# Fewer, larger attention loads, later down-weight loads and a shorter run of zero matmuls

## The diff under test

The loads of `raw` of a unit are issued in 2 parts in place of 4, those of `values` in 1 in place of 2, and those of the first 64 rows of `half_values` in 2 in place of 4; the counts that the semaphores wait for follow. The two loads of down weights, which stood in the fifth and sixth unit's loads, stand behind the loads of all units. Ahead of the second group of scores TensorE multiplies zeros once in place of three times.

```diff
-    RAW_PARTS = [(i * QK // 4, (i + 1) * QK // 4) for i in range(4)]
-    RAW_LANDED, V_LANDED = 16 * len(RAW_PARTS), 16 * 7
+    RAW_PARTS = [(0, QK // 2), (QK // 2, QK)]
+    RAW_LANDED, V_LANDED = 16 * len(RAW_PARTS), 16 * 4
...
-                for lo in range(0, NB, NB // 2):
-                    part = slice(lo, lo + NB // 2)
-                    sp.dma_start(values[n % 2][:, part, :], blocks[:, part, :]).then_inc(v_loaded[n % 2], 16)
+                sp.dma_start(values[n % 2][:, :, :], blocks).then_inc(v_loaded[n % 2], 16)
                 sp.dma_start(half_values[n % 2][HALF:TAIL, :, :], halves[HALF:TAIL, :, :]).then_inc(v_loaded[n % 2], 16)
-                for lo in range(0, 2 * NB, NB // 2):
-                    part = slice(lo, lo + NB // 2)
+                for lo in (0, NB):
+                    part = slice(lo, lo + NB)
                     sp.dma_start(half_values[n % 2][0:HALF, part, :], halves[0:HALF, part, :]).then_inc(v_loaded[n % 2], 16)
...
                 load_raw(n)
                 if n in (2, 3):
                     load_up(0, n - 2)
-                elif n in (4, 5):
-                    load_down(0, n - 4)
                 load_values(n)
+            for p in range(2):
+                load_down(0, p)
...
-                        keep_warm((6, 3, 0)[i // 2])
+                        keep_warm((6, 1, 0)[i // 2])
```

## The computation

```python
def attn(q, k, v):
    scores = scale * q @ k.T                       # kept: key < n_sink, or 0 <= query - key < window
    a = softmax(where(keep, scores, -1e9))
    return a @ v
def moe(x):   h = x @ w_in;   return (h * clip(h + 3, 0, 6) / 6) @ w_out
def moe2(x):  h = x @ w_in2;  return (h / (1 + exp(-1.702 * h))) @ w_out2
out = moe2(moe(tokens_by_features(attn(q, k, v))))
```

## The kernel as it stood

| what | value |
|---|---|
| median of 3 runs | 595.17 us |
| profiled execution, its own time | 596.08 us |
| span in that profile | 594.2 us |
| TensorE busy | 586.7 us (99%) |
| VectorE busy | 406.3 us (68%) |
| ScalarE busy | 271.0 us (46%) |
| GpSimd busy | 163.4 us (28%) |
| data moved | 121.47 MB, mean 204 GB/s |

### Profiler output for the unedited kernel

How to read it: one execution, slowest core, us unless ns; L and a number is a source line. 1 busy time by engine, 2 the same in 40 slices (tenths; PEclk the granted TensorE clock), 3 DMA queues, 4 the chain that set the end, 5 groups by cost and what they waited for, 6 DMA issues and landing times.

```text
span 594.2 us, 12672 instructions
## 1 busy us (share of the span) xinstructions
PE 586.7 (99%) x4825; PEld 528.2 (89%) x4825; DVE 406.3 (68%) x816; ACT 271.0 (46%) x599; POOL 163.4 (28%) x167
## 2 busy tenths in 40 slices
PE   9999999999999999999999999999999999999997
PEld 7888889989899898998989899898998989899896
DVE  7799977689985556764565986899655566645543
ACT  6789865646552323433134664465322134322322
POOL 1235335789600000000003788892000000000000
PEclk9999999999999999999999999999999999999999
DMA  8777672767964635445351587688548354465601
GB/s 230 224 196 207 183 299 80 306 235 272 407 243 138 230 128 192 180 146 225 124 216 66 197 297 285 215 323 316 191 140 302 126 211 162 157 214 194 233 15 71
DMA packets 23116, 121.47 MB, mean 204 GB/s; under 512 B 2816, under 2 KB 11264, under 8 KB 16928
## 3 DMA queue, kind: packets, MB, share of 16 engines
q1 hardware_dynamic: 22640, 120.52, 57.1%
q10 hardware_dynamic: 432, 0.39, 0.2%
HBM read 88.39 MB, written 32.51 MB: 203 GB/s over the span
## 4 chain that ended last, share of the span: by engine, by line
PE 88%; DVE 4%; issue 2%; ACT 2%; SPq 1%; POOL 1%; DMA 1%; DVEq 0%; ACTq 0%; POOLq 0%
PE psum L1042 12%; PE psum L1044 12%; PE psum L1043 12%; PE psum L1083 7%; PE psum L1082 7%; PE psum L1084 7%; PE psum L1077 6%; PE psum L1078 6%; PE psum L1079 6%; PE psum L963 2%; PE psum L1005 2%; PE psum L980 1%; PE psum L981 1%; DVE gated L903 1%; PE psum L990 1%
## 5 line engine op out<-in xcount | busy, mean ns | idle before, releaser
L1042 PE MATMUL psum<-x_split,up_split 128*128 128x256 f32 x672 | 190.6, 284 | 0.4 <-POOL up_split L540 0.4
L1044 PE MATMUL psum<-x_split,up_split 128*128 128x256 f32 x672 | 190.1, 283 | 0.0
L1043 PE MATMUL psum<-x_split,up_split 128*128 128x256 f32 x672 | 190.1, 283 | 0.0
L1042 PEld LDWEIGHTS psum<-x_split,up_split 128*128 128x128 f32 x672 | 128.8, 192 | 3.7 <-POOL up_split L540 1.7
L1043 PEld LDWEIGHTS psum<-x_split,up_split 128*128 128x128 f32 x672 | 128.8, 192 | 1.6
L1044 PEld LDWEIGHTS psum<-x_split,up_split 128*128 128x128 f32 x672 | 128.8, 192 | 0.0
L540 POOL TENSOR_TENSOR up_split<-up_raw,up_split 128x512 fp32r<-128x512 f32 (+1 forms) x32 | 38.2, 1211 | 185.5 <-ACT up_split L624 185.5
L885 DVE TENSOR_TENSOR hidden<-psum,hidden 128x512 f32<-128x512 f32 x48 | 32.9, 686 | 77.7 <-PE psum L1044 77.7
L683 ACT ACTIVATE gated<-hidden,one_half 128x512 f32<-128x512 f32 x48 | 32.4, 717 | 99.2 <-DVE hidden L896 99.2
L1077 PE MATMUL psum<-gated_split,down_split 128*128 128x512 f32 x192 | 75.0, 391 | 0.0
L1078 PE MATMUL psum<-gated_split,down_split 128*128 128x512 f32 x192 | 75.0, 391 | 0.0
(11 more groups left out here) (89 smaller groups left out, 1005.4 us busy)
## 6 DMA issues: line engine op xcount, KB each, us to landing
up_split<-kept_up SPq DMA_DIRECT2D x32, 1792.0 KB, 7.4
kept_up<-up_split SPq DMA_DIRECT2D x16, 1792.0 KB, 8.6
up_raw<-w SPq DMA_DIRECT2D x16, 512.0 KB, 4.6
down_raw<-w SPq DMA_DIRECT2D x16, 512.0 KB, 9.3
raw<-qk SPq DMA_DIRECT2D x28, 195.5 KB, 3.4
values<-v_keys SPq DMA_DIRECT2D x16, 192.0 KB
half_values<-v_halves SPq DMA_DIRECT2D x32, 96.0 KB
out<-y_stage SPq DMA_DIRECT2D x12, 256.0 KB, 8.6
```

The source lines that it names most:

```text
L1042: pe.matmul(product_at(q), w_high, x_high, start=d == 0, stop=False)
L1043: pe.matmul(product_at(q), w_high, x_low, start=False, stop=False)
L1044: last = pe.matmul(product_at(q), w_low, x_high, start=False, stop=d == 1)
```

## Expected

The prediction took attention, the first 80 us, to be bound by a chain of waits almost wholly through TensorE. Its sum was 595.2 - 0.6 (zeros) - 0.9 (loads) = 593.7 us, range 592.5 to 595.2.

## Measured

New time over old: 1.0101, so slower.

The changed kernel takes 601.5 us (median of 10 executions, 597.06 to 603.23), the kernel before 595.07 us (594.55 to 596.74 in 10). The ratio is 1.0101, with a 95% interval of 1.0079 to 1.0123: about 6 us slower. The execution that was profiled took 602.34 us, its span is 600.3 us.

The account below looks back on a forecast made before the run.

Parts of the forecast that it names:

- TensorE waits 0.87 us for the fifth unit's raw block, and with fewer issues this disappears.: Loads in attention: fewer issues let the fifth unit's raw block be issued some 3 us earlier, saving 0.9 us.
- The 2.39 us that the prediction read for issuing two loads of values: SyncE in attention: a unit's values issue in 2.39 and 2.39 us, the next raw block behind them in 2.67 us.
- The strongest way to the other side: Start of attention: less filler keeps TensorE slow longer, costing about 2.5 us, ending near 596.5 us; chance of slower 0.11.
- The zeros: Ahead of the second group of scores: cutting two of three zero matmuls saves 1.0 us at most, net 0.6 us.
- The down weights and the stages behind: Down weights leave mid-attention but still come before use; matrix stages behind, bound by TensorE, should only shift.
- both gains of this prediction: In attention: 0.6 us from fewer zeros at the start, 0.9 us from the vanished wait for the fifth unit's raw.

Follow-up runs that it names:

- all loads paced: Changed kernel, second unit's values held until its raw landed, and from the third unit raw held until the values issued before it landed: 599.79 us, ratio 1.0063.
- first loads paced: Changed kernel with SyncE waiting for raw of the second unit to land before issuing that unit's values: 600.63 us, ratio 1.0082.

## Looking back

### Why the prediction was wrong

The changed kernel was forecast at 593.7 us and took 601.5 us against 595.07 us. The main cause is the merging of the loads: with 6 issues a unit alone, the old zeros and the old place of the down weights, the kernel took 602.22 us beside 596.11 us, a ratio of 1.0086, which is the whole loss within the intervals. In the profiled execution of the changed kernel it acts through two stops of TensorE in attention, above all one for late instructions, and through the clock behind them.

**"TensorE waits 0.87 us for the fifth unit's raw block, and with fewer issues this disappears."** The wait is gone, and between the twelfth and thirteenth of the 24 pairs of attention steps the changed kernel gains 0.88 us. But this is not shown to be the fewer issues' doing: with the 11 issues kept, the kernel with the zeros cut alone and the one with a load of up weights moved ahead had no such wait either, and gained 0.89 and 0.90 us there. The 2.39 us that the prediction read for issuing two loads of values were not typical: in the seven other units of that trace the same two took 0.80 to 1.08 us.

The step that failed is the one left out here. The prediction counted issue time on SyncE as pure cost and put what merging does to other transfers at nothing. Issue time also spread the loads: the same bytes around 22 us were issued within 3.4 us in place of 7.1 us, and TensorE's next instructions came late behind them and stopped it for 2.63 us. That bytes in flight do this was tested, as told below; that it is the quicker issue, and not the larger packets (queue 1 moved the same bytes in 18,192 in place of 22,640), is argued.

**The first stop, 1.56 us at 13.39 us.** The chain of waits of the changed kernel shows it as one transfer:

```profile
4.94 8.32 DMA raw<-qk
```

Raw of the second unit, issued by 5.37 us, landed at 13.26 us; before, issued by 7.99 us, it landed at 11.92 us, 0.5 us before it was wanted. The second unit's values were issued right behind it. With those values held back until raw had landed, raw came at 11.96 us and the wait was 0.47 us. How much of this stop the merging makes is open: with the zeros cut alone and the old loads, raw landed at 13.33 us and TensorE waited 1.29 us at the same place.

**The second stop, 2.63 us up to 30.89 us.** The copy that the profile names as its releaser was not what TensorE needed; its next block of instructions was late. Two counts over the eight traces support it. All eleven stops of TensorE in attention for which no data was late (0.40 to 3.15 us, whatever releaser is named) end 1.10 to 1.56 us after a packet of queue 8, which therefore is taken as the queue of TensorE's instructions. And they stand only behind 213, 334, 453, 570 or 687 matmuls, whatever matmul comes next; this one and those of five variants stand behind 453. With the zeros cut alone TensorE runs the same matmuls with the old loads, and didn't stop there. The queues of the changed kernel from 24 to 28 us and from 28 to 30 us (packets, MB, share of 16 engines):

```profile
q1 hardware_dynamic: 397, 1.07, 95.0%
q14 instruction: 1, 0.01, 1.3%
...
q1 hardware_dynamic: 172, 0.57, 72.0%
q8 instruction: 1, 0.02, 3.3%
```

And those of the kernel before from 24 to 28 us:

```profile
q1 hardware_dynamic: 613, 0.94, 80.5%
q8 instruction: 1, 0.02, 1.5%
```

While loads fill 95% of the engines no packet of queue 8 comes; it starts at 28.43 us, takes 1.06 us, and TensorE goes on 1.40 us after its end. In the kernel before the same fetch began at 24.11 us, ahead of need. In a variant that also loads the second unit's raw ahead of its values, taking the bytes out of the loads of the third and later units, with every issue and TensorE's program kept, brought the fetch from 25.64 to 22.08 us, the stop from 2.60 to 0.68 us and the time from 600.63 to 594.65 us. Putting one 512 KB load ahead of a fetch in the old kernel made a stop of 2.31 us out of 0.40 us, by a fetch at 21.03 in place of 19.40 us. The Trainium skill ("Runtime: NRT & Kernel Launch", section "Instruction fetch mechanics") says that an engine's instructions are refilled in 16 KiB blocks over a DMA queue of its own, the next block while the current one runs. The trace agrees on the size: the queue moved 24 packets with 0.39 MB. The same section of the Trainium skill calls the cost of a block's edge mostly hidden. Here the measurement differs: 2.63 us at this edge.

**The clock.** The strongest way to the other side was named as a TensorE that stays slow for longer at the start, with 596.5 us. The slow level did come, but at another place: the granted clock was 0.56 from 14 to 17 us and near 0.5 from 30.9 to 37 us, after each of the two stops. Attention is 24 pairs of steps; by the starts of their first scores, before and after, the slow stretches cost 1.5 us (fourth to fifth pair), 1.65 us (eighth to ninth, less the stop) and 0.9 us (ninth to tenth), about 4.1 us. So the sum for this execution is: stops 4.2 us, clock 4.1 us, less 2.5 us of gains (0.89 up to the second pair, 0.88 at the load, 0.73 between the fifth and seventh pairs, where the old kernel had its own short stop for instructions), and 0.4 us in small pieces: 6.15 us. Its mean granted clock was 0.991; the ten executions had 0.991 to 0.997, so in most of them the clock's share is smaller.

**The zeros.** The prediction took two of the three zero matmuls, read as 1.65 us together, to be worth 1.0 us, less 0.4 us handed back by slow scores: 0.6 us. The second pair of steps did begin 0.89 us sooner, with scores at 0.27 us. But this is not shown to be the zeros' doing either. With all three kept it began 1.11 us sooner with the 6 issues alone and 0.83 us sooner with a load of up weights moved ahead: there the three took 0.96 and 0.98 us, and the trace's first record of the granted clock stands at 4.62 and 5.43 us in place of 7.38 us. With the zeros cut alone TensorE waited 0.51 us for VectorE behind the one that was left, and the pair began at 6.30 us, against 6.29 us with three. So the 1.65 us belonged to an execution in which TensorE became fast late, and otherwise the zeros mostly fill a wait. With this part alone the ratio was 0.9983 (0.9965 to 1.0001), no difference that is shown.

**The down weights and the stages behind.** The feed-forward layers were said only to shift, and did: the pair of steps that ends attention is 6.15 us later and the span 6.1 us longer. Moving the down weights alone was not run; both stops come before 37.12 us, where the first of them was issued in the old order.

Left open: whether the fetch of instructions waits in a queue behind the loads or is asked for later when they are many. The runs show only that bytes in flight delay it. Why some stops are followed by the lower clock and others not is open too.

### What to carry to other kernels

Issue time on a DMA queue can also pace the transfers: before merging loads, look at what else must pass while they are in flight, the next operand and the instruction packets in the list of queues. A stop of TensorE whose named releaser was long done, or that is put down to "issue", should be held against the times of the instruction queue's packets. And an engine that bounds a stage should be charged not only the stop but the lower clock that may follow it, which in the profiled execution cost about as much again. A cost that is read off one execution should be looked for in a second one before it is counted as a gain: both gains of this prediction also came in kernels that kept what it was to be gained from.

### What was not expected of the hardware

- One packet of 16 KB of instructions, delayed from ahead of need to 28.43 us, stopped TensorE for 2.63 us; from the end of the packet to the next matmul passed 1.40 us; in the kernel before, whose fetch from 19.40 us took 0.99 us, it was 1.22 us.
- A stop does not always bring the clock down: after 1.56 and 2.63 us (the changed kernel), 2.53 and 1.75 us (the 6 issues alone) and 3.15 us (with all loads paced) it fell, after 1.50 us (the 6 issues alone), 1.29 us (zeros cut alone), 2.60 us (first loads paced) and 2.31 us (one load moved ahead) it stayed at 1.00 in the profiled execution. The kernel with the first loads paced had spans of 594.7 us at a mean granted clock of 0.999 and 598.5 to 599.6 us at 0.994.
- The last of the 16 shares of one load can come long after the first: the second half of raw of the second unit landed from 10.76 to 13.26 us.
